# Attention values in two groups per pair, row sums on ScalarE, first MLP weights split in halves over all pairs

## The chip, the cores and the metric

The kernel runs on one core of a Trainium2 chip. The metric is the time of one execution in device microseconds. The engines that work in it: PE (TensorE, matmuls and transposes; PEld is its weight load), DVE (VectorE), ACT (ScalarE), POOL (GpSimd) and SP (SyncE, which issues nearly all DMAs).

## What is computed

Causal attention with a bias from running sums over 4 batches, 8 heads, 576 positions of 64 values, then two MLPs over the 2304 tokens. Cut to what matters:

```python
scores = scale * np.matmul(q, k.transpose(0, 1, 3, 2))           # (4, 8, 576, 576)
cum = np.cumsum(np.maximum(s, 0.0), axis=-1)
bias = -(cum[:, :, :, None] - cum[:, :, None, :])
scores = np.where(causal, -1e9, scores + np.minimum(bias, 0.0))
attn = np.exp(scores - scores.max(-1, keepdims=True))
attn = attn / (attn.sum(-1, keepdims=True) + 1e-09)
x = np.matmul(attn, v)                  # rearranged to (2304, 512)
h = (x @ w1) * (x @ w2) @ w3 @ w_out    # first MLP
# second MLP: h @ w_in, softmax times itself, layer norm, @ w_out
```

## The kernel before

Heads are worked two at a time: 16 pairs. All products of float32 values are made of parts: `hi` is the value rounded to the fp32r format, `lo` the rest, and hi*hi, hi*lo and lo*hi are added up in PSUM.

**A pair on PE.** The scores of a pair come in seven units (UNITS: blocks of 128 rows of one or both heads; the last one is the tail of 64 rows). For each unit: `scores` (L511) on PE into a PSUM bank, `row_max` (L1020) on DVE, `exps` (L806) on ACT, which also gathers the row sums in `rsum`, `transposes` (L548) on PE, and a copy of the turned block into pT (`copy_pT`, on ACT for units in ACT_COPIES, else on DVE). `values` (L577) multiplies pT with v; before, in three groups, units 0 and 1 behind step 2, units 2 and 3 behind step 4, units 4 and 5 behind step 6 (VALUES_AT). `values_tail` does the tail in the next pair's step 0. `pair` (L641) is one list of steps u = 0 to 6; in step u PE turns unit u of pair p and computes the scores of unit u + 4, from u = 3 on those of pair p + 1. So the scores of pair p + 1 begin in step 3 of pair p, behind the transposes of unit 3, and the mask matmul L545 of unit 6 ends step 2.

**Division.** `rsume` (L1075, row sums plus an epsilon) and `rinv` (L1079) on DVE, `widen_rinv` on ACT, `spread_rinv` on PE, `copy_rinv` (L831) on ACT into `rmain`, and then `divide_main` (L1041) on DVE multiplies the values by it, before at the start of DVE's next pair.

**Operands.** POOL runs `prep` for each pair, five instructions: kst from kraw (L404), the parts qhi (L411, L412) and qlo (L414, L415). It may begin with pair p when the scores of pair p - 2 are done (`next_pair`). DVE adds `k_lo` (L994): half of kst, needed for the scores. SP then copies the pair's kst and rows of the bias to kb (`load_kb`, L282), which can start when L404 of this pair is done. `scores` of unit 0 waits for `prep`, `k_lo` and kb.

**Weights of the first MLP.** Eight chunks of 128x1024 (w12). SP loads each into one of two buffers `raw` (`load_raw`, L258), POOL splits it into wa_hi (L435) and wa_lo (L437) in `split_w`. Chunk n may be loaded when chunk n - 2 is split (`wlo_ready`). Before, POOL splits one whole chunk behind `prep` in each of the pairs 2 to 9.

**SP's list** is worked in order, and a wait in it holds up all behind it. Before, for the pairs that matter here:

```python
def load_pair(p, par, more=True):
    if not isinstance(p, int) or p > 0:
        load_kb(p, par)
    e.wait_ge(prep_step, PREP * (p + 1))
    load_q(p + 1)
    if more:
        e.wait_ge(klo_ready, p + 1)
        load_k(p + 2, par)
    if not isinstance(p, int) or p >= 2:
        e.wait_ge(pv_all, p - 1)
        load_v(p, par)
for p in range(NWA):
    load_pair(p, p % 2)
    if p >= 2:
        load_raw(p)
```

Of the kernel before, what the change touches and what calls it, by code (L numbers as in the profile page):

```python
# [14 lines left out]
P = 128  # L15
# [41 lines left out]
PTOFF = [P * sum(BLOCKS[:u]) for u in range(NU + 1)]  # L57
RT = PTOFF[NU] + P
PTW = RT + P
VALUES_AT = {2: (0, 1), 4: (2, 3), 6: (4, 5)}  # L60
REL_AT, RELLO_AT = 2, 4
PREP = 5
EARLY = 5
CUM_STEPS = 4

TB = 4
KLO_STEP = 1
ACT_COPIES = (1, 4, 6)
TOB, TOC = 5, 2 * P
OB = 6  # L70
RB = 7
# [2 lines left out]
def attention_mlp(nc, qT, kT, v_main, v_tail, s_in, w3T, w_out1, w12, w_in, w_out2, g, w3o_dram, rel_dram, out):  # L74
# [12 lines left out]
    with ctx:  # L87
# [144 lines left out]
        def _(e):  # L232
# [25 lines left out]
            def load_raw(n):  # L258
                if n >= RAWS:
                    e.wait_ge(wlo_ready, n - RAWS + 1)  # L260
                if n < NWA:
                    src = w12[n]
                elif n < NWA + NWO:
                    if n == NWA:
                        e.wait_ge(w3o_stored, 16)
                    m = n - NWA
                    src = w3o_dram[:, :, m * P:(m + 1) * P]
                else:
                    src = w_out2[n - NWA - NWO]
                dst = raw[:, n % RAWS, :]  # L270
                if NWA <= n < NWA + NWO:
                    dst = dst.rearrange("p (k n) -> p k n", n=P)
                e.dma_start(dst, src).then_inc(raw_loaded[n % RAWS], 16)
# [30 lines left out]
# [10 lines that stand above are left out]
                    e.wait_ge(pv_all, p - 1)  # L314
                    load_v(p, par)

            for p in range(NWA):
                load_pair(p, p % 2)
                if p >= 2:
                    load_raw(p)  # L320
            with e.Fori(NWA // 2, PAIRS // 2 - 1) as i:
                for par in range(2):
                    load_pair(2 * i + par, par)
            load_pair(PAIRS - 2, 0, False)
            load_kb(PAIRS - 1, 1)
            e.wait_ge(pv_all, PAIRS - 2)
# [16 lines left out]
        def _(e):  # L343
# [75 lines left out]
            def split_w(n):  # L419

                e.wait_ge(raw_loaded[n % RAWS], 16 * (n // RAWS + 1))
                r = raw[:, n % RAWS:n % RAWS + 1, :]
                if n < NWA:
                    hi, lo = wa_hi[:, n:n + 1, :], wa_lo[:, n:n + 1, :]
                elif n < NWA + NWO:
                    hi, lo = wo_hi[:, n - NWA:n - NWA + 1, :], wo_lo[:, n - NWA:n - NWA + 1, :]
                else:
                    m = n - NWA - NWO
                    hi, lo = wb_hi[:, NWI + m:NWI + m + 1, :], wb_lo[:, NWI + m:NWI + m + 1, :]
                    halves = raw[:, n % RAWS, :].rearrange("p (h n) -> p h n", h=2)  # L430
                    gains = g_sb[:, 2 * m:2 * m + 2, :].broadcast_to([P, 2, CHUNK // 2])
                    e.tensor_tensor(halves, halves, gains, ALU.mult).then_inc(gw_scaled, 1)
                    e.wait_ge(gw_scaled, m + 1)
                    e.wait_ge(ab_mm, FT * TILES)
                e.tensor_tensor(hi, r, one[:, :, :].broadcast_to([P, 1, CHUNK]), ALU.mult).then_inc(whi_ready, 1)  # L435
                e.wait_ge(whi_ready, n + 1)
                e.tensor_tensor(lo, r, hi.bitcast(f32), ALU.subtract).then_inc(wlo_ready, 1)  # L437

            def next_pair(p, par, i):

                e.wait_ge(scores_ready[NU - 1], p - 1)
                prep(p, par, i)

            prep(1, 1, 0)
            for p in range(2, NWA + 2):
                next_pair(p, p % 2, p // 2)
                if p == 2 + NWA // 2:
                    e.wait_ge(w3o_stored, 16)
                split_w(p - 2)
            with e.Fori(NWA // 2 + 1, PAIRS // 2) as i:  # L450
                for par in range(2):
                    next_pair(2 * i + par, par, i)
            e.wait_ge(x_ready, PAIRS)
            for n in range(NWA, NWA + NWO):
                split_w(n)
# [16 lines left out]
        def _(e):  # L472
# [168 lines left out]
            def pair(p, i, par, before, more):  # L641


                def next_scores(u):
                    if u < 3:
                        scores(p, i, par, 4 + u)
                    elif more:
                        scores(p + 1, i + par, 1 - par, u - 3)
                    else:
                        mlp1_hidden(0, u - 3)  # L650

                for u in range(NU):
                    if before and u == 1:
                        next_scores(u)
                        transposes(p, u)
                    else:
                        transposes(p, u)
                        if before and u == 0:
                            values_tail(p - 1, 1 - par)
                        if u == NU - 1 and not more:  # L660
                            transpose_last(p)
                            spread_rinv(p)
                        next_scores(u)
                    if u == NU - 1 and more:
                        transpose_last(p)
                        spread_rinv(p)
                    if u in VALUES_AT:
                        values(p, i, par, VALUES_AT[u])

            e.wait_ge(consts_ready, 1)  # L670
            e.wait_ge(cum_step, CUM_STEPS)
# [11 lines left out]
                    pair(2 * i + par, i, par, True, True)  # L683
            pair(PAIRS - 2, PAIRS // 2 - 1, 0, True, True)
            pair(PAIRS - 1, PAIRS // 2 - 1, 1, True, False)
            values_tail(PAIRS - 1, 1)
            mlp1_hidden(0, 4)
            e.wait_ge(x_ready, PAIRS)
# [91 lines left out]
        def _(e):  # L780
# [25 lines left out]
            def exps(p, par, u):  # L806
# [12 lines left out]
                    ins = e.activation(dst, src, ACT.Exp, bias=nmax[:, s:s + 1], accum_out=rsum[:, par, s:s + 1])  # L819
                ins.then_inc(exp_done[u], 1)  # L820

            def widen_rinv(p):
                e.wait_ge(rinv_ready, p + 1)
                since(e, rinv_spread, p)
                e.activation(rwide[:, :, :], rinv[:, 0:2 * QT, :].broadcast_to([P, 2 * QT, D]), ACT.Copy)\
                    .then_inc(rwide_ready, 1)
# [23 lines left out]
            def pair(p, i, par, before, more):  # L850
                for u in range(NU):
                    if u == 5:
                        widen_rinv(p)
                    if u in ACT_COPIES:
                        copy_pT(p, u)
                    if u == NU - 1 and not more:
                        copy_rinv(p)
                    if u < 3:
                        exps(p, par, 4 + u)
                    elif more:  # L860
                        exps(p + 1, 1 - par, u - 3)
                    else:
                        mlp1_hidden(0, u - 3)
                    if u == NU - 1 and more:
                        copy_rinv(p)
                    if u == 0 and not more:


                        e.wait_ge(x_ready, PAIRS - B + 1)
                        e.wait_ge(scores_ready[NU - 1], PAIRS - 1)  # L870
                        x_split(0)

# [93 lines left out]
        def _(e):  # L966
# [100 lines left out]
                    .then_inc(ablo_ready, 1)  # L1067

            def pair(p, i, par, before, more):
                if before:  # L1070
                    divide_main(p - 1)
                for u in range(NU):
                    if u == 3:
                        e.wait_ge(exp_done[NU - 1], p + 1)
                        e.tensor_scalar(rsume[:, :], rsum[:, par, :], EPS_SUM, None, ALU.add)\  # L1075
                            .then_inc(rsume_ready, 1)
                    if u == 4:
                        e.wait_ge(rsume_ready, p + 1)
                        e.reciprocal(rinv[:, :, 0], rsume[:, :]).then_inc(rinv_ready, 1)  # L1079
                    if u not in ACT_COPIES:  # L1080
                        copy_pT(p, u)
                    if u == 0 and before:
                        divide_tail(p - 1)
                    if u == NU - 1 and not more:
                        copy_pT(p, NU)
                    if u < 3:
                        row_max(p, 4 + u)
                    elif more:
                        row_max(p + 1, u - 3)
                    else:  # L1090
                        mlp1_hidden(0, u - 3)
                    if u == NU - 1 and more:
                        copy_pT(p, NU)
                    if u == KLO_STEP and before and more:
                        k_lo(p + 1, 1 - par)
                    if u == 1 and not more:
                        x_split(0)

# [129 lines left out]
```

## Time and profile before

| | us |
|---|---|
| median of 3 runs | 790.76 |
| lowest, highest | 785.7, 804.59 |
| profiled execution | 786.88 |
| its span | 785.2 |

The span runs from the first to the last instruction. The first 57 us make w3 @ w_out and the bias, attention follows until about 282 us, the MLPs until the end. PE is busy for 96% of the span, DVE for 51%, ACT for 35%, POOL for 29%. A row of the timeline gives start, length, engine, line, operation, what is written and read, the number of merged instructions, and in brackets the idle time of the engine ahead of it with what ended it.

### The profile page before, as it was taken

How to read it: one execution, taken by the hardware profiler on the slowest of the kernel's cores; microseconds unless marked ns; L12 is line 12 of the kernel's file. 1: busy time of each engine (PE TensorE's matmuls, PEld its weight loads, DVE VectorE, ACT ScalarE, POOL GpSimd, SP SyncE). 2: the span in 40 equal slices, each digit the busy share in tenths (PEclk: the TensorE clock that was granted, in tenths of full speed). 3: DMA queues.
4: the chain of work that ended last, by engine and by line, in shares of the span. 5: the costliest groups of instructions: out<-in, count | busy, mean ns of one | idle time of the engine just before them, and what ended most of it. 6: DMA issues, size and time to landing. Idle time of an engine off the chain costs nothing.

```text
span 785.2 us, 12937 instructions
## 1 busy us (share of the span) xinstructions
PE 755.8 (96%) x4902; PEld 671.2 (85%) x4902; DVE 400.1 (51%) x654; ACT 275.5 (35%) x607; POOL 225.6 (29%) x161
## 2 busy tenths in 40 slices
PE   8898999999989999999999999999799999999998
PEld 6787777777767899999999999999688888888886
DVE  5647677777677332230221302212986656656653
ACT  4335656566546322231222312212322222222222
POOL 6217999996451063000000000001930000000000
PEclk9999999999999999999999999999999999999999
DMA  7387868567542014000000000000100000000001
GB/s 224 121 252 222 205 172 216 159 150 180 127 122 72 2 53 163 1 0 1 0 0 0 0 0 0 0 1 1 53 1 24 17 27 24 16 27 24 16 27 40
DMA packets 25623, 53.79 MB, mean 69 GB/s; under 512 B 5120, under 2 KB 13312, under 8 KB 25472
## 3 DMA queue, kind: packets, MB, share of 16 engines
q1 hardware_dynamic: 25456, 51.37, 23.2%
q10 hardware_dynamic: 144, 2.10, 0.6%
q8 instruction: 16, 0.26, 0.1%
q14 instruction: 7, 0.06, 0.0%
HBM read 41.19 MB, written 7.55 MB: 62 GB/s over the span
## 4 chain that ended last, share of the span: by engine, by line
PE 70%; DVE 14%; ACT 6%; issue 5%; DMA 2%; SPq 1%; POOL 0%; DVEq 0%; ACTq 0%
PE ps L637 25%; PE ps L752 13%; PE ps L727 12%; PE ps L698 12%; ACT prob L819 4%; DVE nmax L1029 4%; DVE kst L996 3%; DVE pT L1038 2%; PE ps L736 2%; PE ps L495 2%; DVE wb_lo L1115 2%; PE ps L594 1%; PE ps L562 1%; DMA qraw<-qT 1%; DMA w_raw<-w_out 1%
## 5 line engine op out<-in xcount | busy, mean ns | idle before, releaser
L637 PE MATMUL ps<-x_hi,wa_hi 128*128 128x384 f32 x384 | 128.8, 335 | 0.0
L637 PE MATMUL ps<-x_hi,wa_lo 128*128 128x384 f32 x384 | 128.3, 334 | 0.0
L637 PE MATMUL ps<-x_lo,wa_hi 128*128 128x384 f32 x384 | 128.3, 334 | 0.0
L1063 DVE TENSOR_TENSOR ab<-a_sb,ps 128x384 f32<-128x384 f32 x48 | 26.6, 554 | 187.8 <-ACT a_sb L846 187.8
L819 ACT ACTIVATE prob<-ps,nmax 128x128 f32<-128x128 f32 (+2 forms) x144 | 79.5, 558 | 83.0 <-DVE nmax L1029 83.0
L435 POOL TENSOR_TENSOR wb_hi<-raw,one 128x1024 fp32r<-128x1024 f32 x4 | 9.3, 2325 | 242.8 <-PE ps L637 242.6
L637 PEld LDWEIGHTS ps<-x_hi,wa_hi 128*128 128x128 f32 x384 | 72.1, 188 | 0.2 <-issue 0.2
L637 PEld LDWEIGHTS ps<-x_lo,wa_hi 128*128 128x128 f32 x384 | 72.1, 188 | 0.0
L637 PEld LDWEIGHTS ps<-x_hi,wa_lo 128*128 128x128 f32 x384 | 72.1, 188 | 0.0
L1029 DVE TENSOR_REDUCE nmax<-ps 128x1 f32<-128x384 f32 (+4 forms) x112 | 67.0, 611 | 5.5 <-PE ps L535 2.5
L846 ACT ACTIVATE a_sb<-ps 128x384 f32<-128x384 f32 x48 | 23.6, 492 | 129.3 <-PE ps L637 129.3
L698 PE MATMUL ps<-ab_hi,wo_hi 128*128 128x384 f32 x192 | 64.3, 335 | 0.0
L698 PE MATMUL ps<-ab_hi,wo_lo 128*128 128x384 f32 x192 | 64.2, 334 | 0.0
L698 PE MATMUL ps<-ab_lo,wo_hi 128*128 128x384 f32 x192 | 64.2, 334 | 0.0
L463 POOL TENSOR_TENSOR st<-st,mhalf 128x1 f32<-128x1 f32 x18 | 9.9, 549 | 186.1 <-DVE st L1150 186.1
L562 PE MATMUL ps<-ident,prob 128*128 128x128 f32 x384 | 61.4, 282 | 0.1
L727 PE MATMUL ps<-wb_hi,y_hi 128*128 128x512 f32 x144 | 56.6, 393 | 4.5 <-DVE wb_lo L1115 3.9
L594 PE MATMUL ps<-pT,vv 128*64 128x128 f32 x640 | 45.5, 280 | 13.2 <-DVE pT L1038 12.2
L752 PE MATMUL ps<-wb_hi,zT_hi 128*128 128x512 f32 x144 | 57.5, 399 | 0.0
L727 PE MATMUL ps<-wb_hi,y_lo 128*128 128x512 f32 x144 | 56.2, 390 | 0.0
L752 PE MATMUL ps<-wb_lo,zT_hi 128*128 128x512 f32 x144 | 56.1, 390 | 0.0
L752 PE MATMUL ps<-wb_hi,zT_lo 128*128 128x512 f32 x144 | 56.1, 389 | 0.0
(133 smaller groups left out, 1600.8 us busy)
## 6 DMA issues: line engine op xcount, KB each, us to landing
qraw<-qT SPq DMA_DIRECT2D x32, 288.0 KB, 4.3
kraw<-kT SPq DMA_DIRECT2D x32, 288.0 KB, 5.3
kb<-kst SPq DMA_DIRECT2D x16, 288.0 KB
out<-osb SPq DMA_DIRECT2D x18, 256.0 KB, 2.0
vv<-v_main SPq DMA_DIRECT2D x16, 256.0 KB, 5.2
raw<-w SPq DMA_DIRECT2D x8, 512.0 KB, 5.8
w_raw<-w3T SPq DMA_DIRECT2D x7, 512.0 KB, 3.4
w_raw<-w_out SPq DMA_DIRECT2D x8, 256.0 KB, 4.3
```

What stands on the lines that cost most here:

```text
L495: mm = e.matmul(ps[:, m, :], x[:, par, m * P:(m + 1) * P], y[:, par, F:F + DM], start=False, stop=stop and t == 2)
L562: mm = e.transpose(ps[:, TB + u % 2, slot * P:(slot + 1) * P], prob[:, x:x + P], ident[:, :])
L594: mm = e.matmul(ps[64 * c:64 * c + 64, OB, P * t:P * t + P], v[:, c, j, :], pT[:, block:block + P], start=(j == 0), stop=(j == t))
L637: mm = e.matmul(o, x[:, f, ws], y[:, k, :], start=(k == 0 and t == 0), stop=(k == KT - 1 and t == 2))
L698: mm = e.matmul(ps[:, 4 + m, 0:NT], x[:, m, f * P:(f + 1) * P], y[:, f, :], start=(f == 0 and t == 0), stop=(f == FT - 1 and t == 2))
L727: mm = e.matmul(ps[:, half, :], x[:, k, :], y[:, k, cols], start=(k == 0 and t == 0), stop=(k == KT - 1 and t == 2))
L752: mm = e.matmul(ps[:, 4 + buf, :], x[:, f, :], y[:, NWI + f // 2, ws], start=(f == 0 and t == 0), stop=(f == FT - 1 and t == 2))
L819: ins = e.activation(dst, src, ACT.Exp, bias=nmax[:, s:s + 1], accum_out=rsum[:, par, s:s + 1])
L846: e.activation(a_sb[:, f % 2, :], ps[:, 2 * (f % 2), 0:NT], ACT.Copy).then_inc(a_copied, 1)
L996: e.scalar_tensor_tensor(kst[par][64:P, :, :], kraw[par][64:P, :, :], SCALE, kst[par][64:P, :, :].bitcast(f32), ALU.mult, ALU.subtract)\
L1029: e.tensor_reduce(nmax[:, s:s + n], src, axis, ALU.max, negate=True).then_inc(nmax_ready[u], 1)
L1063: e.tensor_tensor(ab[:, f % 2, :], a_sb[:, f % 2, :], ps[:, 2 * (f % 2) + 1, 0:NT], ALU.mult)\
```

## The change

- `values` of a pair in two groups: units 0 to 3 behind step 4, units 4 and 5 in step 0 of the next pair, behind its first transposes and ahead of `values_tail`.
- The copy of unit 2's pT moves from DVE to ACT. `rsume` moves from DVE (step 3) to ACT (`sums`, behind the exps of unit 6).
- On DVE `k_lo` and `divide_main` change places: `k_lo(p + 1)` at the start of pair p, `divide_main(p - 1)` at the end of its step 1.
- POOL splits the first MLP's weights in halves of 512 columns: both halves of chunk 0 behind `prep(1)`, then one half behind the `prep` of each pair p from 2 to 15, chunk p // 2, half p % 2.
- SP loads the chunks 2 to 7 behind the loads of the pairs 0, 2, 4, 6, 8, 10. Its loop over pairs is written out.
- The split of x for the first MLP's first tile waits for `xmain_ready` of the pairs 0 to 12 instead of `x_ready`.

```diff
-VALUES_AT = {2: (0, 1), 4: (2, 3), 6: (4, 5)}
+EARLY_UNITS, LATE_UNITS = (0, 1, 2, 3), (4, 5)
+EARLY_AT = 4
-KLO_STEP = 1
-ACT_COPIES = (1, 4, 6)
+ACT_COPIES = (1, 2, 4, 6)
@@ SP
-            for p in range(NWA):
+            for p in range(PAIRS - 2):
                 load_pair(p, p % 2)
-                if p >= 2:
-                    load_raw(p)
-            with e.Fori(NWA // 2, PAIRS // 2 - 1) as i:
-                for par in range(2):
-                    load_pair(2 * i + par, par)
+                if p % 2 == 0 and p < 2 * (NWA - RAWS):
+                    load_raw(RAWS + p // 2)
@@ POOL
+            def split_half(n, half):
+
+                if half == 0:
+                    e.wait_ge(raw_loaded[n % RAWS], 16 * (n // RAWS + 1))
+                cols = slice(DM * half, DM * half + DM)
+                r, hi, lo = (x[:, y:y + 1, cols] for x, y in ((raw, n % RAWS), (wa_hi, n), (wa_lo, n)))
+                e.tensor_tensor(hi, r, one[:, :, :].broadcast_to([P, 1, DM]), ALU.mult).then_inc(whi_ready, 1)
+                e.wait_ge(whi_ready, 2 * n + half + 1)
+                ins = e.tensor_tensor(lo, r, hi.bitcast(f32), ALU.subtract)
+                if half == 1:
+                    ins.then_inc(wlo_ready, 1)
...
             prep(1, 1, 0)
-            for p in range(2, NWA + 2):
+            e.wait_ge(rello_ready, 1)
+            for half in range(2):
+                split_half(0, half)
+            for p in range(2, PAIRS):
                 next_pair(p, p % 2, p // 2)
-                if p == 2 + NWA // 2:
+                if p == NWA:
                     e.wait_ge(w3o_stored, 16)
-                split_w(p - 2)
-            with e.Fori(NWA // 2 + 1, PAIRS // 2) as i:
-                for par in range(2):
-                    next_pair(2 * i + par, par, i)
+                split_half(p // 2, p % 2)
@@ PE, pair
                         if before and u == 0:
+                            values(p - 1, i, 1 - par, LATE_UNITS)
                             values_tail(p - 1, 1 - par)
...
-                    if u in VALUES_AT:
-                        values(p, i, par, VALUES_AT[u])
+                    if u == EARLY_AT:
+                        values(p, i, par, EARLY_UNITS)
@@ ACT
+            def sums(p, par):
+
+                e.wait_ge(exp_done[NU - 1], p + 1)
+                since(e, rinv_ready, p)
+                e.activation(rsume[:, :], rsum[:, par, :], ACT.Copy, bias=EPS_SUM).then_inc(rsume_ready, 1)
...
                         exps(p, par, 4 + u)
+                        if u == 2:
+                            sums(p, par)
...
-                        e.wait_ge(x_ready, PAIRS - B + 1)
+                        e.wait_ge(xmain_ready, PAIRS - B + 1)
@@ DVE, pair
-                if before:
-                    divide_main(p - 1)
+                if before and more:
+                    k_lo(p + 1, 1 - par)
                 for u in range(NU):
-                    if u == 3:
-                        e.wait_ge(exp_done[NU - 1], p + 1)
-                        e.tensor_scalar(rsume[:, :], rsum[:, par, :], EPS_SUM, None, ALU.add)\
-                            .then_inc(rsume_ready, 1)
...
-                    if u == KLO_STEP and before and more:
-                        k_lo(p + 1, 1 - par)
+                    if u == 1 and before:
+                        divide_main(p - 1)
```

## Rows read from the trace of the kernel before

**Rows 1.** Stretches: bounds, length, busy us (instructions) by engine, PEclk, DMA share, GB/s.
```profile
139.44:151.99 12.55, 11.85 (x123) 9.50 (x125) 9.26 (x19) 7.60 (x24) 12.39 (x8) 1.00 0.69 186
...
189.74:201.96 12.22, 11.85 (x123) 9.50 (x125) 8.93 (x19) 7.60 (x24) 7.13 (x5) 1.00 0.75 192
201.96:217.04 15.08, 13.23 (x123) 10.81 (x125) 10.65 (x19) 7.83 (x25) 7.11 (x5) 0.89 0.49 122
217.04:230.79 13.75, 11.84 (x124) 9.49 (x125) 10.46 (x19) 7.51 (x24) 7.09 (x5) 1.00 0.60 154
```

**Rows 2.** Timeline of POOL, the starts of three turns.
```profile
64.37 0.45 POOL L415 TENSOR_TENSOR qlo<-qraw,qhi 64x128 fp32r<-64x128 f32 x1
...
132.05 2.11 POOL L404 TENSOR_TENSOR kst<-kraw,eighth 128x1152 fp32r<-128x1152 f32 x1
...
136.44 2.38 POOL L414 TENSOR_TENSOR qlo<-qraw,qhi 64x1024 fp32r<-64x1024 f32 x1
138.79 1.57 POOL L415 TENSOR_TENSOR qlo<-qraw,qhi 64x128 fp32r<-64x128 f32 x1
...
142.28 2.35 POOL L437 TENSOR_TENSOR wa_lo<-raw,wa_hi 128x1024 fp32r<-128x1024 f32 x1
...
204.14 1.89 POOL L411 TENSOR_TENSOR qhi<-qraw,one 128x1024 fp32r<-128x1024 f32 x1
```

**Rows 3.** Waits of PE: us in total, times, longest.
```profile
PE ps L594 <- DVE pT L1038: 12.2, 14, 1.9
```

**Rows 4.** Timeline of DVE: one pair's start, two later instructions.
```profile
133.68 0.41 DVE L1035 COPY pT<-ps 128x256 f32<-128x256 f32 x1
135.61 0.69 DVE L1045 TENSOR_TENSOR xT<-ps,rmain 128x512 f32 x1 [1.52 <-ACT rmain L831]
...
138.35 1.69 DVE L996 SCALAR_TENSOR_TENSOR kst<-kraw,kst 64x1152 fp32r<-64x1152 f32 x1
...
200.85 1.36 DVE L996 SCALAR_TENSOR_TENSOR kst<-kraw,kst 64x1152 fp32r<-64x1152 f32 x1
...
204.36 1.69 DVE L1075 TENSOR_SCALAR rsume<-rsum 128x9 f32<-128x9 f32 x1 [0.90 <-ACT prob L819]
```

**Rows 5.** Timeline of ACT and PE at a pair's end.
```profile
196.30 0.62 ACT L837 ACTIVATE pT<-ps 128x512 f32<-128x512 f32 x1
196.52 0.44 PE L594 MATMUL ps<-pT,vv 128*64 128x128 f32 x4
```

**Rows 6.** Timeline of PE around the end of a pair's scores.
```profile
201.75 0.21 PE L545 MATMUL ps<-maskt,identb 128*128 128x64 bf16 x1
201.88 0.88 PE L594 MATMUL ps<-pT,vv 128*64 128x128 f32 x12
...
203.00 0.31 PE L531 MATMUL ps<-kst,qhi 128*128 128x128 f32 x1
```

**Rows 7.** Timeline of PE: an early wait, and marks of pairs 1 and 15.
```profile
22.37 0.47 PE L495 MATMUL ps<-w_hi 128*128 128x512 f32 x1 [3.90 <-DVE w_lo L1006]
...
64.87 0.33 PE L531 MATMUL ps<-kst,qhi 128*128 128x128 f32 x1 [1.07 <-POOL qlo L415]
...
75.22 0.21 PE L545 MATMUL ps<-maskt,identb 128*128 128x64 bf16 x1
...
256.48 0.20 PE L545 MATMUL ps<-maskt,identb 128*128 128x64 bf16 x1
```

**Rows 8.** Timeline of SP's queue: two issues with no other transfer under way.
```profile
233.07 0.50 SPq L284 DMA_DIRECT2D kb<-kst  x1
...
551.90 0.33 SPq L273 DMA_DIRECT2D raw<-w_out  x1
```

**Rows 9.** DMA's busy tenths in 40 slices: 232 to 240 us, 550 to 556 us.
```profile
DMA  0000000000095979965000000000000000000000
...
DMA  0000000000000000000175999999964000000000
```

**Rows 10.** PE's stretch behind the 3.90 us: length, PE busy, PEclk, DMA share, GB/s.
```profile
24.00:25.00 1.00, 1.00 (x3) 0.50 1.00 361
```

More of the change, by code:

```diff
@@ L422, in split_w @@
                 r = raw[:, n % RAWS:n % RAWS + 1, :]
-                if n < NWA:
-                    hi, lo = wa_hi[:, n:n + 1, :], wa_lo[:, n:n + 1, :]
-                elif n < NWA + NWO:
+                if n < NWA + NWO:
                     hi, lo = wo_hi[:, n - NWA:n - NWA + 1, :], wo_lo[:, n - NWA:n - NWA + 1, :]
@@ L435, in split_w @@
                 e.tensor_tensor(hi, r, one[:, :, :].broadcast_to([P, 1, CHUNK]), ALU.mult).then_inc(whi_ready, 1)
-                e.wait_ge(whi_ready, n + 1)
+                e.wait_ge(whi_ready, NWA + n + 1)
                 e.tensor_tensor(lo, r, hi.bitcast(f32), ALU.subtract).then_inc(wlo_ready, 1)
+            def split_half(n, half):
[8 more added lines that the diff above has]
+                    ins.then_inc(wlo_ready, 1)
             def next_pair(p, par, i):
@@ L685, in _ @@
             pair(PAIRS - 1, PAIRS // 2 - 1, 1, True, False)
+            values(PAIRS - 1, PAIRS // 2 - 1, 1, LATE_UNITS)
             values_tail(PAIRS - 1, 1)
```

## The prediction

> **What bounds it now.** Read first the busy table by stretch of single attention pairs [rows 1]. I mark a pair p by T(p), the end of its last mask matmul (L545), and S(p), the first matmul of its scores (L531); S(p+1) follows T(p), with the transposes of unit 3 between. From T(2) to T(10) a pair takes about 12.55 us (one row stands for eight), and POOL is busy for 12.39 of them: its turn of five preparing instructions (`prep`) and one split of a first MLP weight, 12.6 us from 132.05 to the end of L437 at 144.63 [rows 2], sets the pace. From T(10) on, POOL splits nothing more. One pair then takes 12.22 us with PE busy for 11.85 of it, so PE is the floor; but the next two take 15.08 and 13.75, although PE's work is the same (123 or 124 matmul records).
>
> The list of waits says what PE lacks [rows 3]: `values` waits for pT, copied by DVE, 12.2 us in 14 places. DVE's timeline says why it is late in the slow pairs [rows 4]: `rsume` (L1075), nine columns, takes 1.69 us at 204.36, and it ends at 206.05 as POOL's L411 ends (204.14 + 1.89 = 206.03, [rows 2]). The two engines shut each other out. The same rows show it the other way round: `k_lo` (L996) takes 1.36 us at 200.85, with POOL mostly at rest, and 1.69 at 138.35 beside POOL's L414; L415 behind it takes 1.57 us instead of the 0.45 of 64.37 [rows 2, 4].
>
> **What the change gives.** (1) `rsume` leaves DVE for ACT, which showed no such lengthening; the price on ACT lies between nothing and the 0.62 us of a 512-column copy [rows 5]; nine columns are nearer to nothing, and I take 0.25. Unit 2's pT copy (384 columns) goes to ACT also, at no more than the same 0.62. ACT is busy for 7.60 of 12.22 us [rows 1], becomes some 8.4, and its idle time hides both; without that cover they would delay the next pair's exps by 0.85 us a pair. (2) With all four early units at step 4, `values` meets pT long copied, so the 0.35 to 1.9 us waits of [rows 3] go. (3) The first half of `values` leaves the place right behind T(p), where some 0.8 of the 1.04 us from T (201.96) to S (203.00) lay [rows 6]: T to S becomes 0.3 to 0.4 us, I take 0.4, and the rest of the pair from S to the next T is 11.5. (4) The later units move behind the next pair's first transposes. These wait for pT of unit 6, which ACT copies from 196.30 to 196.92, while PE was free at 196.52 [rows 5]: a new wait of at most 0.4 us. ACT's chain starts about 1 us sooner, so I charge 0.1. (5) `divide_main` no longer makes DVE wait 1.52 us for `rmain` at the pair's start [rows 4]; `k_lo`, 1.36 us, fills that hole, and `divide_main`, 0.69 us, takes its old place. DVE, busy for 8.93 of 12.22 us [rows 1], has room for both orders: nothing lost, and at most the 0.67 us between them won, which PE's floor hides. (6) POOL's turn loses half a split and falls from 12.6 to about 10 us, below PE's.
>
> A pair without stalls then takes P = 11.9 us: PE's 11.85 and 0.1 of (4), the bounds being 11.85 and 12.22. T(1) to T(15) is now 256.68 - 75.43 = 181.25 us [rows 7]. Fourteen pairs of 11.9 are 166.6: a gain of **14.6 us**. More is not to be had in attention.
>
> The Trainium skill (Perfetto Trace Analysis, Identifying the Most-Contended Engine) warns that matmul busy share is a poor measure of TensorE's headroom and that the weight loads' busy share is better. PEld is busy for 9.50 of 12.22 us [rows 1], so by it P could fall towards 9.5 and the gain towards 48 us. The trace speaks against it here: the matmul behind T starts 0.13 us after the one before it [rows 6]. What it would give is rival 4.
>
> **What the change costs: SP's queue.** SP works through its list in order. `load_raw` moves: after pair p's loads, for even p up to 10, it now loads weight 2 + p/2, and for that it waits until POOL has finished both halves of weight p/2. POOL does the second half after `prep(p+1)`. So SP stands still until POOL's whole turn p+1 is over, and behind it in the queue stands kb(p+1) (L284, L286), which PE needs at S(p+1) and which could go after the first of the five `prep` instructions. Before, the wait was for the split of turn p itself, and kb(p+1) could go as soon as L404 of turn p+1 had ended.
>
> *Pair 1.* kb(1) had no such wait ahead of it: S(1) waited for POOL's L415 alone [rows 7]. Now it waits for weight 0, which POOL splits after `prep(1)`, done at 64.37 + 0.45 = 64.82 [rows 2]. A half split has 512 columns. The product, from L404 (1152 columns, 2.11) and L411 (1024, 1.89), grows by 1.7 ns a column: 1.0 us for 512. The subtraction, from L415 (128 columns, 0.45) and L414 (1024, 2.38), by 2.15 ns: 1.3. With 0.1 between them a half is 2.4 us; the bounds are half a full split (L437's 2.35 and a product of 1.89, so 2.1) and a whole one (4.3). Two halves end at 69.6, and SP issues raw, then kb. How long until kb is there? raw alone was issued at 551.90 [rows 8] and moved from 552.85 to 554.65: 40 slices of 0.15 us, busy from the 20th to the 31st [rows 9], so it is through 2.75 us after its issue. kb alone, issued at 233.07, moved from 234.2 to 235.8: 1.6 us of transfer, through after 2.7 us [rows 8, 9]. One behind the other on the same engines: 2.75 + 1.6 = 4.35, and 0.35 until PE sees it: 4.7 us. The bounds are 3.2 (side by side) and 5.5 (apart). So S(1) = 69.65 + 4.7 = 74.35 instead of 64.87 [rows 7]: **+9.5 us**. From S(1) to T(1), the 12 `values` records that were behind T(0) and come later now take some 0.8 us [rows 6]: **+0.8**.
>
> *Pairs 3, 5, 7, 9, 11.* POOL begins `prep(p+1)` 0.1 to 0.2 us after T(p-1). Its five instructions take 138.79 - 132.05 + 0.45 = 7.2 us; `k_lo` stands now at the start of DVE's pair, which is at 134.09, 5.35 us ahead of T(6) at 139.44 [rows 1, 4], so 6.5 after T(p-1); it falls into L414 and then holds up L415 by 1.1 us as in [rows 2]; the half split takes 2.4. Sum: 0.2 + 7.2 + 1.1 + 2.4, about 11 us after T(p-1). kb is there at 15.7; PE wants it at P + 0.4 = 12.3. A stall of 3.4 us, five times: **+17 us**. Without the collision of `k_lo` it is 2.3 (11.5 us in all), with the side-by-side bound for the transfer too 0.8 (4 us). From pair 12 on nothing stands behind the wait, since the last such load comes after pair 10.
>
> *The clock.* At 22.37 PE came back from 3.90 us of idleness, and the granted clock then fell to 0.50 (1.2 of 2.4 GHz) [rows 7, 10]. In the pair of 15.08 us, with 1.85 us of PE idle, it was 0.89, in the next one, with 1.91 us idle, 1.00: a fall costs their difference, 1.33 us [rows 1]. The new stalls, 3.4 us five times and 10.5 us once, lie nearer to the 3.90 us that brought a fall. I charge six: **+8 us**; the bounds are 1 and 6 falls (1.3 and 8).
>
> **Sum.** -14.6 + 9.5 + 0.8 + 17 + 8 = +20.7; in the last pair the 0.8 us of `values` behind T no longer cover what the first MLP's matmuls wait for, and I add 0.5 for it. Against the profiled execution's 786.88 us this is 808 us. The median of the runs shown, 790.76, lies 3.9 above that execution, so the change is 2.2 to 2.7%. The MLP stages are untouched: POOL's next splits start when attention ends.
>
> **Rivals.**
> 1. *Only pair 1 pays.* POOL's half split ends sooner, or kb overtakes raw, and the odd kb comes in time. It decides at 7.6 us after T(p-1) for SP's wait, against the 11.0 worked out; for it speaks that POOL's turn has slack, against it that raw's wait stands behind the whole turn. Sum: -14.6 + 9.5 + 0.8 + 1.3 + 0.5 = -2.5: 784 us. With stalls of 1.5 us and two falls it is 795. This is the not-slower side; I give it 784 to 800.
> 2. *SP's wait hides altogether*, pair 1 too: 786.9 - 14.6 + 1.3 = 774 us. It would need kb(1) ahead of 64.87, though weight 0 can't be split before 64.82.
> 3. *A pair stays at 12.55.* ACT's longer list or the collisions of `k_lo` with POOL set the pace: nine unstalled stretches at +0.65 are 6 us more, 814; with falls of 2 us each, 818 or more.
> 4. *PE's pair shrinks to 9.5*, as the loads' share would allow. The stretch from T(p-1) to S(p+1) stays 15.7, so only nine stretches gain 2.4 each: 21.6 less than 808, 786 us.
>
> **Chances.** The forecast (800 to 816) 0.55; rival 1 0.22; rival 2 0.06; rival 3 0.14; rival 4 0.03. A measurement of this kernel tells about 2% from no change, and the line lies at 803 to 807 by the base taken: of the forecast some two thirds lie above it, of rival 3 all, so slower 0.50. Faster by 2% needs rival 2 and more: 0.03. The rest, 0.47, is within 2%. The range 784 to 820 leaves out rival 2, the top of rival 3, and little of the others.
>
> **What would show it.** In the profile after: PE idle for some 10 us ahead of L531 near 64 us, and for about 3.4 us ahead of S(3), S(5), S(7), S(9), S(11), with kb's issue on SP right behind a raw issue, some 11 us after T(p-1); even pairs, and 12 to 15, near 11.9 us; `rsume` gone from DVE and no waits at `values`; granted clock near 0.5 behind the long stalls. Wrong would be kb issued ahead of raw's wait, stalls under 1 us, or POOL's half split far from 2.4 us.

## The result: 4.5% slower, and the profile after

| | before | after |
|---|---|---|
| median, us | 789.13 (4 runs) | 823.33 (4 runs) |
| lowest, highest | 785.7, 804.59 | 821.34, 825.21 |
| profiled execution, its span | 786.88, 785.2 | 823.36, 821.6 |

The ratio is 1.045, with a 95% interval of 1.040 to 1.050; it leaves out the run of 804.59 us, which fell in a slower state. The forecast was 808 us with a range to 820: the sign and the places were right, the size was too small by 15 us.

The page of the kernel after, busy time by engine and the chain that ended last:

```profile
PE 766.0 (93%) x4902; PEld 686.5 (84%) x4902; DVE 393.2 (48%) x622; ACT 286.0 (35%) x639; POOL 226.5 (28%) x177
...
PE 76%; POOL 8%; DMA 5%; DVE 5%; SPq 2%; ACT 2%; issue 1%; POOLq 0%; ACTq 0%
```

PE's share fell from 96% to 93% although it has the same work. The waits of PE in the kernel after (who waits for whom: us in total, times, longest) say for what:

```profile
PE ps L538 <- DMA kb<-rel_dram: 31.6, 6, 11.5
PE ps L569 <- ACT pT L852: 8.6, 16, 1.0
...
PE ps L644 <- DVE x_lo L1075: 0.8, 1, 0.8
```

The 12.2 us of [rows 3], `values` waiting for DVE's copies, are gone. In their place stand six waits for kb, the first scores operand. Here is one of them, at pair 7, in the timelines of POOL, of SP's queue and of PE (start, us, engine line, operation, idle before). In this kernel L401 to L412 are `prep`, L440 and L442 the half split, L538 is the first scores matmul and L552 the last mask matmul:

```profile
158.38 1.57 POOL L412 TENSOR_TENSOR qlo<-qraw,qhi 64x128 fp32r<-64x128 f32 x1
159.91 1.03 POOL L440 TENSOR_TENSOR wa_hi<-raw,one 128x512 fp32r<-128x512 f32 x1
161.03 1.27 POOL L442 TENSOR_TENSOR wa_lo<-raw,wa_hi 128x512 fp32r<-128x512 f32 x1
```

```profile
162.33 0.37 SPq L273 DMA_DIRECT2D raw<-w  x1
162.75 0.50 SPq L284 DMA_DIRECT2D kb<-kst  x1
163.29 0.51 SPq L286 DMA_DIRECT2D kb<-rel_dram  x1
163.85 1.78 SPq L247 DMA_DIRECT2D qraw<-qT  x2
```

```profile
163.25 0.21 PE L552 MATMUL ps<-maskt,identb 128*128 128x64 bf16 x1
163.29 0.53 PE L569 MATMUL ps<-ident,prob 128*128 128x128 f32 x3
168.05 0.47 PE L538 MATMUL ps<-kst,qhi 128*128 128x128 f32 x1 [4.23 <-DMA kb<-rel_dram]
```

POOL's second half of weight 3 ends at 162.30, SP issues raw at 162.33 and kb right behind it, and PE, ready at 163.8, starts at 168.05. The busy table of the kernel after, by stretch (start and end, length, then busy us and instructions of PE, PEld, DVE, ACT and POOL, granted clock, DMA share, GB/s): an undisturbed pair; the stall at pair 7; what follows it, in two pieces; and a pair at the end of attention.

```profile
151.59:163.46 11.87, 11.31 (x123) 9.48 (x123) 8.98 (x16) 8.35 (x27) 10.47 (x7) 1.00 0.16 35
163.46:168.05 4.59, 0.36 (x3) 0.12 (x2) 1.22 (x2) 1.62 (x6) 2.11 (x1) 0.92 1.00 265
168.05:174.00 5.95, 5.95 (x38) 5.35 (x38) 1.24 (x3) 2.83 (x10) 3.25 (x3) 0.50 1.04 233
174.00:182.58 8.58, 8.11 (x84) 6.61 (x83) 7.34 (x12) 3.75 (x10) 4.10 (x5) 0.99 0.51 132
267.58:279.29 11.71, 11.24 (x123) 9.46 (x123) 9.02 (x16) 8.22 (x27) 10.48 (x7) 1.00 0.38 92
```

An undisturbed pair is 11.7 to 12.1 us where [rows 1] showed 12.55, 12.22, 15.08 and 13.75. But five pairs now take 18.6 to 19.0: the stall, and behind it (at pair 7) 5.95 us at a granted clock of 0.50, 1.2 of the 2.4 GHz, in which PE does 38 matmuls.

The whole difference of 36.5 us between the spans, by the marks T(p) and S(p):

| stretch | after less before, us |
|---|---|
| start, up to S(0) | +1.2 |
| S(0) to S(1): wait for kb(1) | +9.5 |
| S(1) to T(1): 1.15 of moved work, 2.85 of low clock | +4.0 |
| T(1) to T(15), pairs without stall and at full clock (14 x 11.83, the mean of pairs 2, 4 and 6, against 181.25) | -15.6 |
| five odd stalls, 4.27 on average above the 0.12 of T to S without one | +21.35 |
| low clock behind them, 5 x 2.76 (14.46 from S to T for 11.7), and 0.1 of rounding | +13.9 |
| T(15) to the end | +2.2 |

### The profile page after: what moved, and what is told of

It reads as the page before. It is cut to its first block, busy times and chain, and to the rows that moved or that the text cites. A ratio compares the mean times of both kernels' runs of the same rounds, so it can differ in the third digit from the quotient of the medians.

```text
span 821.6 us, 12848 instructions
## 1 busy us (share of the span) xinstructions
PE 766.0 (93%) x4902; PEld 686.5 (84%) x4902; DVE 393.2 (48%) x622; ACT 286.0 (35%) x639; POOL 226.5 (28%) x177
## 4 chain that ended last, share of the span: by engine, by line
PE 76%; POOL 8%; DMA 5%; DVE 5%; SPq 2%; ACT 2%; issue 1%; POOLq 0%; ACTq 0%
PE ps L644 25%; PE ps L761 12%; PE ps L736 12%; PE ps L707 11%; PE ps L601 4%; PE ps L569 3%; DMA kb<-rel_dram 3%; PE ps L745 2%; PE ps L538 2%; POOL qlo L411 2%; PE ps L502 2%; DVE wb_lo L1128 1%; PE ps L539 1%; POOL qhi L408 1%; POOL kst L401 1%
## 5 line engine op out<-in xcount | busy, mean ns | idle before, releaser
L538 PE MATMUL ps<-kst,qhi 128*128 128x128 f32 (+3 forms) x128 | 51.6, 410 | 31.6 <-DMA kb<-rel_dram 31.6
L569 PE MATMUL ps<-ident,prob 128*128 128x128 f32 x384 | 64.0, 291 | 8.7 <-ACT pT L852 8.6
L569 PEld LDWEIGHTS ps<-ident,prob 128*128 128x128 f32 x384 | 44.1, 149 | 16.6 <-issue 8.6
L538 PEld LDWEIGHTS ps<-kst,qhi 128*128 128x128 f32 x128 | 27.7, 216 | 34.3 <-DMA kb<-rel_dram 21.3
```

The source lines that it names most:

```text
L538: e.matmul(o, q[:, cols], k[:, c, 0:w], start=(n == 0), stop=False)
L569: mm = e.transpose(ps[:, TB + u % 2, slot * P:(slot + 1) * P], prob[:, x:x + P], ident[:, :])
```

## The experiments

Diffs are against the kernel after unless they say otherwise. The kernel before ran beside them on the same chip (medians of 788.93 us for f1 and the b's, 789.04 for the c's, 786.68 for d1, f2, f3 and f4); ratios are to that, and kernels from different chips are compared by them.

### One half at a time

`b1_regroup` is the kernel before with the attention part alone: values in two groups, sums on ACT, the exchange of `k_lo` and `divide_main`. Weights, SP's list and POOL's list stay as they were.

```diff
 # kernel before, plus:
-VALUES_AT = {2: (0, 1), 4: (2, 3), 6: (4, 5)}
+EARLY_UNITS, LATE_UNITS = (0, 1, 2, 3), (4, 5)
-ACT_COPIES = (1, 4, 6)
+ACT_COPIES = (1, 2, 4, 6)
... sums() on ACT, k_lo at the pair's start, divide_main behind step 1
```

> The kernel before with the attention part of the change alone (values in two groups, sums and one more copy on ACT, k_lo and divide_main exchanged); chunks split whole, in pairs 2 to 9, and loaded as before. Theory (SP's queue): no stall; POOL still sets 12.4 us for eight pairs, the pairs from 10 on fall from 12.2 to 15.1 us to 11.7, the last pair is 2 us longer: 778 to 782 us. Rival (the attention part makes the loss): above 800 us.

781.55 us, ratio 0.990 (0.988 to 0.993). Pairs 4 to 9 take 12.55 us, while POOL splits a whole chunk behind each `prep`, and those behind them 11.71 to 12.1 (one is 12.73). The waits at `values` are gone. This part by itself gains some 7 us.

`b2_halves` is the other part alone: the kernel before with half splits and SP's list as in the kernel after.

```diff
 # kernel before, plus:
+            def split_half(n, half):
...
-            for p in range(NWA):
+            for p in range(PAIRS - 2):
                 load_pair(p, p % 2)
-                if p >= 2:
-                    load_raw(p)
+                if p % 2 == 0 and p < 2 * (NWA - RAWS):
+                    load_raw(RAWS + p // 2)
```

> The kernel before with the weights' part of the change alone: halves over all pairs on POOL and SP's list as changed; attention as before. Theory (SP's queue): the six stalls of the changed kernel are there, 10 us ahead of S(1) and 4 us ahead of each of S(3) to S(11), with the falls of the clock behind them, and none of the gain of the regrouping: 823 to 835 us. Rival (attention part to blame): about 786 us, as before.

810.41 us, ratio 1.028 (1.026 to 1.031). PE's waits in it:

```profile
PE ps L601 <- DVE pT L1045: 16.4, 12, 2.1
PE ps L538 <- DMA kb<-rel_dram: 11.7, 3, 10.9
```

The stall before pair 1 is there, the odd ones nearly not: T to S is 1.68 and 1.76 in two of them and 1.04 to 1.08, the usual value of this order, in three. That was not what the forecast for this kernel said. The reason is in the old order's own stall. DVE's timeline of b2, `rsume`:

```profile
142.55 1.70 DVE L1082 TENSOR_SCALAR rsume<-rsum 128x9 f32<-128x9 f32 x1 [0.90 <-ACT prob L826]
...
157.57 0.17 DVE L1082 TENSOR_SCALAR rsume<-rsum 128x9 f32<-128x9 f32 x1 [0.90 <-ACT prob L826]
```

In every second pair, up to pair 12, the nine columns take 1.70 us beside POOL, and such a pair takes 13.7 to 15.3 us; in the four of over 15 us the clock falls behind it too (0.88 from S to T). SP's wait for the weight ends 9.92 us after T(5) there (149.81 less 139.89); with the 5.6 us that raw and kb then take, kb is at PE 15.5 us after T(5), and the pair and its usual 1.04 us, 16.35 together, cover that. So the two parts are not additive: -7.1 and +21.1 us by themselves, +35.3 together (differences of the means that the ratios compare). By these times the attention part makes the pair 11.8 us long, and with that uncovers the late kb.

`b3_halves_odd` is b2 with the weights loaded behind the odd pairs (p = 1, 3, ...), where the wait is for halves that POOL finished long ago.

```diff
-                if p % 2 == 0 and p < 2 * (NWA - RAWS):
+                if p % 2 == 1 and p < 2 * (NWA - RAWS):
```

> The kernel before with the halves on POOL, but the chunks loaded behind the odd pairs; attention as before. Theory (SP's queue): no stalls for kb. POOL now follows PE in every pair, so rsume on DVE is held up by POOL's L411 in every pair, as in the pairs of 13.75 us of the kernel before: 14 pairs of 13.3 to 13.8 us, 790 to 798 us. If rsume's collisions are rare, 12.2 us a pair and 775 us.

801.67 us, ratio 1.015 (1.011 to 1.019). No wait for kb is left, but the collision comes in nearly every pair now (eight pairs of 13.69 to 13.77 us, one of 14.1, four of 15.0 to 15.7), and the time lies above what was expected. With the old attention the halves lose even where SP is not held up; they need `rsume` off DVE.

### The wait in SP's list

`f1_raw_odd` puts the same one line into the kernel after: all of the change stays, only the loads of the weights 2 to 7 stand behind the pairs 1, 3, ..., 11 instead of 0, 2, ..., 10.

```diff
-                if p % 2 == 0 and p < 2 * (NWA - RAWS):
+                if p % 2 == 1 and p < 2 * (NWA - RAWS):
```

> The changed kernel with one edit: the loads of the first MLP's chunks 2 to 7 stand behind the loads of the odd pairs 1, 3, 5, 7, 9, 11 instead of the even pairs 0 to 10, so that SP's wait for POOL's second half no longer stands ahead of kb of that pair. Theory (SP's queue): all six stalls of PE ahead of S(1), S(3) ... S(11) go and with them the falls of the clock; fourteen pairs of 11.7 us each instead of 181 us in all before, S(1) back near 65 us, the last pair 2 us longer than before: about 772 us. Rival (the regrouped values, k_lo's new place or ACT's longer list make the loss): stays above 800 us.

776.81 us (775.81 to 778.11), ratio 0.984 (0.982 to 0.987): 46.5 us less than the kernel after, and less than the kernel before. SP's queue in it, around a load:

```profile
140.46 0.59 SPq L273 DMA_DIRECT2D raw<-w  x1
142.38 0.50 SPq L284 DMA_DIRECT2D kb<-kst  x1
142.93 0.52 SPq L286 DMA_DIRECT2D kb<-rel_dram  x1
```

raw goes 0.29 us after T(6) without a wait for POOL's turn, and kb(8) follows as soon as `prep`'s first instruction has ended (140.25 + 2.11). From T(6) on all pairs take 11.70 to 11.78 us. One wait for kb is left, 3.2 us ahead of S(1) at 66.19, with a fall of the clock behind it (13.17 from S to T). It is put down to kb, but POOL's last `prep` instruction ended at 65.81, because q had come late:

```profile
65.36 0.45 POOL L412 TENSOR_TENSOR qlo<-qraw,qhi 64x128 fp32r<-64x128 f32 x1
```

Here POOL is behind, as before the change, not SP's wait for a weight. The position of one wait in SP's list was worth the whole loss, stalls and clock together.

`c2_kb_first` keeps SP's wait in its place and only puts kb ahead of raw behind it.

```diff
... load_pair leaves kb out where the last argument says so
+                n = RAWS + p // 2
+                late = p % 2 == 1 and n < NWA
+                if late:
+                    e.wait_ge(wlo_ready, n - RAWS + 1)
+                    load_kb(p, 1)
+                    load_raw(n)
+                load_pair(p, p % 2, True, not late)
```

> The changed kernel with SP's wait where it is, but kb issued ahead of the raw chunk behind it. Theory: the wait for POOL's turn is one part of the stall and raw's transfer the other; kb arrives 3 us after the wait instead of 5.7, stalls of 4.4 us become 1.5 to 2, the first one 8.5 instead of 11.4: 16 us less, 806 us, and if the clock does not fall behind the short stalls, 14 us less again, 793 us. Rival (raw's transfer costs nothing, the wait everything): 821 to 825 us.

807.89 us, ratio 1.024. T to S falls from 4.2-4.6 to 2.5-2.7 us, so raw's transfer ahead of kb is some 1.8 us of each stall, and the wait itself the rest. SP's queue and PE at pair 7:

```profile
155.69 0.50 SPq L284 DMA_DIRECT2D kb<-kst  x1
```

```profile
159.39 0.33 PE L542 MATMUL ps<-kst,qhi 128*128 128x128 f32 x1 [2.30 <-DMA kb<-rel_dram]
```

PE starts 3.7 us after kb's issue with nothing ahead of it.

`c3_q_after_kb` tests whether the next pair's q and k, issued right behind kb, slow kb down: SP waits for kb's landing before them.

```diff
+                if p % 2 == 1 and p < 2 * (NWA - RAWS):
+                    e.wait_ge(kb_loaded[par], 32 * (p // 2 + 1))
                 e.wait_ge(prep_step, PREP * (p + 1))
```

> The changed kernel with SP waiting for kb of the pairs 1 to 11 to land before it issues the next q. Theory: in the changed kernel q, k and v issued right behind kb share the DMA engines with it and make it land 5.7 us after raw's issue instead of the 4.7 worked out from each alone; here 4.7, so stalls 1 us shorter: about 817 us. Rival (kb's own rows are slow behind raw): no change, 821 to 825 us.

823.47 us, ratio 1.044, the same as the kernel after. From raw's issue to S it takes 5.2 to 5.35 us instead of 5.5 to 5.7, so sharing costs 0.2 to 0.3 us, where my explanation needed 1. (In its profile T(1) to T(15) is 1.0 us shorter, but S(0) to S(1) 1.3 us longer, since q for pair 1 came later.) SP's queue, PE, and the DMA's busy share and rate in 40 slices of 0.25 us from 160 to 170:

```profile
162.86 0.36 SPq L273 DMA_DIRECT2D raw<-w  x1
163.26 0.50 SPq L284 DMA_DIRECT2D kb<-kst  x1
163.81 0.51 SPq L286 DMA_DIRECT2D kb<-rel_dram  x1
168.15 1.12 SPq L247 DMA_DIRECT2D qraw<-qT  x2
```

```profile
168.17 0.48 PE L540 MATMUL ps<-kst,qhi 128*128 128x128 f32 x1 [3.92 <-DMA kb<-rel_dram]
```

```profile
DMA  0000000000000009589897999962000000000398
GB/s 0 0 0 0 0 0 0 0 0 0 0 0 0 0 0 164 131 279 311 295 328 311 381 399 401 240 129 55 19 18 0 0 0 0 0 0 0 111 369 276
```

With only raw and kb under way the transfers run from the 16th slice to the 28th, with a trickle in two more: they are through 4.1 to 4.6 us after raw's issue, and PE starts 0.7 to 1.2 us after that.

`d1_klo_old` takes the collision of `k_lo` away: `k_lo` and `divide_main` at their old places.

```diff
-                if before and more:
-                    k_lo(p + 1, 1 - par)
+                if before:
+                    divide_main(p - 1)
...
-                    if u == 1 and before:
-                        divide_main(p - 1)
+                    if u == 1 and before and more:
+                        k_lo(p + 1, 1 - par)
```

> The changed kernel with k_lo and divide_main back at their old places on DVE. Theory (the collision is a term of the stall): k_lo no longer falls into POOL's turn between the scores' two ends, so POOL's L412 takes 0.45 instead of 1.57 us and SP's wait ends 1.1 us sooner, 9.6 instead of 10.75 us after T(p-1): the five stalls fall from 4.4 to 3.3 us, 5 to 6 us less in all, 817 us, if DVE's order costs nothing. Rival (k_lo only meets another instruction of POOL's turn at its old place): stalls and time as in the changed kernel, 821 to 825 us.

819.28 us, ratio 1.042. POOL's last `prep` instruction, to be held against the 1.57 us of the kernel after:

```profile
157.41 0.46 POOL L412 TENSOR_TENSOR qlo<-qraw,qhi 64x128 fp32r<-64x128 f32 x1
```

SP's wait then ends 9.9 us after T(p-1) instead of 10.75, and four of the five odd stalls shrink to 2.9-3.1 us (the first is 4.95). But `k_lo` is now late for the scores, T to S is 0.85 in most other pairs, and those take 12.1 to 12.55 us. The exchange was needed for the short pair; its price, the held-up L412, matters only where something stands behind POOL's turn.

### The clock

`c1_fill` has PE multiply zeros while it waits for kb: 32 added matmuls ahead of the scores of the odd pairs 1 to 13. Nothing else differs.

```diff
+                if u == 0 and par == 1 and (not isinstance(p, int) or p == 1):
+                    since(e, exp_done[4], p)
+                    for _ in range(32):
+                        e.matmul(ps[:, 0, 0:2 * P], zeros[:, :], maskd[:, :, :], start=True, stop=True)
```

> The changed kernel with 32 matmuls of zeros on PE ahead of its wait for kb of pairs 1, 3, 5, 7, 9, 11, 13 (about 3.6 us of work, into the bank that the scores then fill). Theory (the clock): the stretch from S(p) to T(p) behind the stalls, 14.5 us, falls to 11.7 because PE is not idle long enough for its clock to fall: 14 us less in pairs 3 to 11, while pair 1 keeps its fall and pair 13, which has no stall, pays 3.5 us: 810 to 814 us. Rival (the extra 2.8 us behind a stall come from engines that start late, not from the clock): 823 to 828 us.

812.19 us, ratio 1.029: 11 us less than the kernel after, with more work. The timeline of PE, and the busy table of the stall before pair 7 and of what follows up to T(7):

```profile
157.57 3.66 PE L522 MATMUL ps<-maskd,zeros 128*128 128x256 bf16 x32
162.02 0.33 PE L542 MATMUL ps<-kst,qhi 128*128 128x128 f32 x1 [0.79 <-DMA kb<-rel_dram]
```

```profile
157.38:162.02 4.64, 3.85 (x36) 3.22 (x35) 1.22 (x2) 1.61 (x6) 2.11 (x1) 1.00 0.99 268
162.02:173.62 11.60, 11.12 (x120) 9.36 (x121) 8.23 (x14) 6.70 (x20) 8.41 (x6) 1.00 0.66 162
```

The stall is as long as it was, 4.64 us, but the clock stays at 1.00 and the pair behind it takes 11.60 instead of 14.4. (Pair 13, which had no stall, got 3.6 us of filler too.) Pair 1, where the filler covers only 3.7 of 12 us, keeps its fall (14.54 from S to T). So the low clock behind the odd stalls comes from PE's idleness and not from late data behind kb.

### Where the gain comes from

`f2_sums_dve` is f1 with `rsume` back on DVE.

```diff
 # f1_raw_odd, plus:
-                        if u == 2:
-                            sums(p, par)
...
+                    if u == 3:
+                        e.wait_ge(exp_done[NU - 1], p + 1)
+                        e.tensor_scalar(rsume[:, :], rsum[:, par, :], EPS_SUM, None, ALU.add)\
+                            .then_inc(rsume_ready, 1)
```

> The version with the chunks loaded behind the odd pairs (776.8 us), but the row sums with epsilon on DVE in step 3, as before. Theory (POOL and DVE shut each other out): rsume, nine columns, meets POOL's L401 or L408 in nearly every pair and waits 0.7 to 2 us there, and PE waits for pT behind it: pairs of 12.2 to 13.7 instead of 11.7 us, 785 to 805 us. Rival (the sums' place is indifferent): 776 to 778 us.

794.27 us, ratio 1.010 (1.007 to 1.013). Its pairs 3 to 14 take 12.88 to 12.96 us. DVE's timeline and PE's first wait say why:

```profile
175.96 0.52 DVE L1090 TENSOR_SCALAR rsume<-rsum 128x9 f32<-128x9 f32 x1 [0.90 <-ACT prob L828]
...
PE ps L601 <- DVE pT L1053: 16.8, 14, 2.8
```

DVE stands still for 0.90 us, until ACT's exps are done, and then 0.35 us longer than the 0.17 of b2, until POOL's L401 ends (174.34 + 2.11 = 176.45; `rsume` ends at 176.48). With the 0.17 itself that makes 1.42 us, and DVE's next copy of pT starts that much later than in f1 (2.13 us after T(8), against 0.71 after T(9) there); the pair grows by 1.2. The collision with POOL is only a quarter of it. [rows 4] had both, 1.69 us and in brackets the 0.90 us of waiting ahead; the prediction read the first alone. On ACT, which has just written the sums, the same nine columns take 0.21 us and wait for nobody; this is f1:

```profile
177.04 0.21 ACT L835 ACTIVATE rsume<-rsum 128x9 f32<-128x9 f32 x1
```

The Trainium skill ("SBUF — State Buffer", Who interferes with whom) says that VectorE and GpSimd share one port pair under an exclusive lock and that ScalarE does not; b2's 1.70 and this 0.21 agree.

`f4_values3` is f1 with `values` in the three old groups.

```diff
 # f1_raw_odd, plus:
-                            values(p - 1, i, 1 - par, LATE_UNITS)
-                    if u == EARLY_AT:
-                        values(p, i, par, EARLY_UNITS)
+                    if u in (2, 4, 6):
+                        values(p, i, par, {2: (0, 1), 4: (2, 3), 6: (4, 5)}[u])
... and the last pair's values behind the loop go too
```

> The version with the chunks loaded behind the odd pairs, but values in three groups at their old places, the rest as changed. Theory (with the sums on ACT the pT copies are never late): the grouping itself gives little, 11.7 to 12.1 us a pair, 776 to 782 us. Rival (the grouping is what takes PE's waits away): waits of 0.35 us and more a pair as before, 12.2 us, 783 to 786 us.

774.08 us (773.07 to 775.1), ratio 0.984 (0.981 to 0.987), the same ratio as f1's on another chip. From pair 6 on its pairs are the shortest of all. One of them against one of f1's, the second line from f1:

```profile
187.07:198.64 11.57, 11.57 (x124) 9.50 (x125) 8.99 (x16) 8.40 (x27) 10.49 (x7) 1.00 0.80 207
```

```profile
187.12:198.83 11.71, 11.24 (x124) 9.46 (x123) 9.01 (x16) 8.22 (x27) 10.47 (x7) 1.00 0.79 203
```

With three groups PE does not stop at all, 11.57 busy in 11.57 us. With two it idles for 0.47 us, in the wait for ACT's pT of unit 6 (the 16 waits for L852 above). The regrouping gave nothing that can be told. The sums on ACT are worth 1.010 against 0.984 (f2), more than the whole gain of f1; the copy of unit 2 on ACT was not tried by itself.

`f3_last_pair` is f1 with the last pair's early values in two groups again.

```diff
 # f1_raw_odd, plus:
-                    if u == EARLY_AT:
+                    if more and u == EARLY_AT:
                         values(p, i, par, EARLY_UNITS)
+                    if not more and u in (2, 4):
+                        values(p, i, par, (0, 1) if u == 2 else (2, 3))
```

> The version with the chunks loaded behind the odd pairs, and in the last pair alone the first units' values in two groups again, behind steps 2 and 4. Theory (the last pair's 2.2 us): PE has the 0.8 us of values to do while x_lo is made, idles 0.8 us less there, and its clock does not fall behind: 1.5 to 2.2 us less, about 775 us. Rival (the tail's loss comes from elsewhere): 776.8 us.

777.22 us, ratio 0.989 (0.986 to 0.992). In its profile T(15) to the end takes 528.42 instead of f1's 530.67 us, as expected, and T(15) comes 0.5 us later. But the four runs of each overlap (776.03 to 778.85 and 775.81 to 778.11), and the total can't be told from f1's.

## Why the prediction fell short

**Right.** The first stall (S(1) at 75.54; 74.35 worked out from a start 1.2 us earlier), the queue order behind it, the five odd places and no others, the half split (1.03 + 1.27 and a gap, 2.4 us), the collision of `k_lo` with L412 (1.57), SP's wait 10.75 us after T(p-1) where 11.0 was worked out. The sums on ACT took 0.21 us for the 0.25 charged, and P came to 11.83 (11.70 to 12.07 in single pairs) where 11.9 was taken: a gain of 15.6 for 14.6.

**The clock, +16.75 for +8.** This is the term that failed. The price of a fall, 1.33 us, came from a pair in which PE had been idle for 1.85 us, and was then used for stalls of 3.4 us, which measured 4.27. The busy table of the kernel before at that fall:

```profile
207.50:211.60 4.10, 4.10 (x21) 3.32 (x21) 2.07 (x5) 3.48 (x12) 1.73 (x2) 0.58 0.51 124
```

0.58 on average over 4.10 us is about 3.4 us at 0.50; behind a stall of the kernel after it was 5.95 us. A fall there cost 2.8 us on average, not 1.33. Six falls bounded the number, but nothing bounded the price of one. The other fall of the kernel before, after 3.90 us of idle [rows 7], would not have given it either. PE's timeline there:

```profile
22.91 0.40 PE L495 MATMUL ps<-w_hi,w_lo 128*128 128x512 f32 x1
23.14 0.39 PE L495 MATMUL ps<-w_hi 128*128 128x512 f32 x1
23.37 0.56 PE L495 MATMUL ps<-w_lo,w_hi 128*128 128x512 f32 x1
...
26.72 0.45 PE L495 MATMUL ps<-w_hi 128*128 128x512 f32 x1
```

Eight matmuls from 23.37 to 26.72 took 3.35 us where eight at 0.23 would take 1.9: a price of 1.5 us. The trace of before has no fall as dear as 2.8; what was wrong was to take its price as known, without an upper end, for a case that it doesn't show. (In rival 1 stalls of 1.5 us with two falls add up to 793 us; its 795 has three.)

**The stalls, 21.35 for 17.** kb took 5.5 to 5.7 us from raw's issue, 5.55 on average, where 4.7 was taken and 5.5 was the upper bound. c3 splits that: transfers alone 4.1 to 4.6 (4.35 taken), from there to PE 0.7 to 1.2 (0.35 taken, with no row behind it), the q behind it 0.2 to 0.3 (nothing taken). PE wanted it 0.3 us sooner (12.0 after T(p-1), not 12.3), since T to S without a stall is 0.12 and not 0.4. SP's earlier issue gave 0.26 back.

**The last pair, +2.2 for +0.5.** PE waits 0.95 us for ACT's copy and 0.81 us for the split x, and then the clock falls once more. The busy table of the kernel after behind these waits:

```profile
293.40:297.00 3.60, 3.60 (x12) 3.60 (x13) 0.93 (x2) 1.04 (x3) 0.00 (x0) 0.53 0.00 0
```

The waits were named, the fall was not. f3, with early values in two groups there, has neither the fall nor the 2.2 us.

**Left over.** The start took 1.2 us more and S(1) to T(1) 0.35 more. With the above and the larger gain: 8.75 + 4.35 + 1.7 + 1.2 + 0.35 - 1.0 = 15.3, what the forecast lacked.

**(2) to (4), the regrouping.** The waits of [rows 3] were put down to the early place of `values`. f4 has the early place and no such waits, and f2, with the place behind step 4 but `rsume` on DVE, has them again: the copies were late because `rsume` stood ahead of them. The new wait of (4) was charged at 0.1 us and is 0.47; the shorter T to S made up for it in the sum, so the error did not show.

**The rivals.** Rival 1 (only pair 1 pays) fell: SP's wait ended at 10.75 us, not before 7.6. Rival 2's 774 us is what the change gives once SP is not held up (f1, 776.8). Rival 3 fell: pairs without stalls take 11.7 to 12.1. Rival 4 fell: f4's pair, in which the profile shows no idle at all, is 11.57 us at 9.50 us of weight loads, and no run has a shorter one. The Trainium skill (Perfetto Trace Analysis, Identifying the Most-Contended Engine) judges TensorE's headroom by its share of peak FLOPs and by the weight loads' busy share; by the second f4's pair would have 2 us left, which no run shows.

## What to carry to other kernels

In a queue that is worked in order, price a moved wait by what stands behind it, and compare its end with the length of the loop's turn: the same late kb cost almost nothing in turns of 15 us and 4.3 us in turns of 11.8, so the two halves of this change were -7 and +21 us apart and +35 together. Charge each stall of TensorE twice, for itself and for the low clock after it, and give that price an upper end where no row has an idle as long. Before a regrouping is credited, look at what the late producer itself was waiting for.

## What the chip showed that was not expected

- The price of a fall is not fixed even for equal idles. In d1, two stalls of 2.94 and 3.02 us, with the pair behind each (busy table, as above):

```profile
191.48:194.42 2.94, 0.45 (x4) 0.21 (x4) 1.75 (x3) 1.93 (x6) 2.42 (x1) 1.00 1.04 272
194.42:206.02 11.60, 11.13 (x119) 9.35 (x120) 6.90 (x14) 6.50 (x20) 7.29 (x6) 1.00 0.75 176
218.57:221.59 3.02, 0.44 (x4) 0.20 (x4) 1.73 (x3) 1.92 (x6) 2.41 (x1) 0.86 1.05 280
221.59:235.96 14.37, 13.89 (x119) 11.82 (x120) 6.90 (x14) 6.50 (x20) 7.29 (x6) 0.79 0.60 143
```

  One costs nothing, the other 2.8 us (and the stalls before pairs 5 and 7, 3.13 and 2.99 us, cost 2.9 and 1.5). What decides between them stays open; in the kernel after the six behind the stalls cost 2.6 to 2.9 us each. In c2, after T to S of 2.5 to 2.7 us, S to T took 13.1 to 13.5, and once 14.67, against 11.7.
- Two waits of under 1 us close together (0.95 and 0.81 at the end of attention in the kernel after, with 0.54 us of work between) were followed by a fall too.
- A copy of 333 KB that nothing stands ahead of (kb in c2) reaches the matmul 3.7 us after its issue, though [rows 8, 9] had it through in 2.7. How the last 1.0 us divides stays open: raw is issued 1.1 us behind it there. In c3, where nothing is issued behind kb, 0.7 to 1.2 us pass between the end of the transfers and PE, and show in none.
